# Feed-forward on one NeuronCore: two matrix products run one after the other per group, or interleaved block by block

### Which function is being tuned?

```python
def _moe2_ref(x, w_in, w_out):
    h = x @ w_in                       # [3072, 384] @ [384, 2048]
    sp = np.where(h > 20.0, h, np.log1p(np.exp(np.minimum(h, 20.0))))
    g = h * np.tanh(sp)
    return (g @ w_out).astype(np.float32)   # [3072, 2048] @ [2048, 384]
```

### Which lines change?

The two products are interleaved. A step is one block of 128 hidden columns; at step s TensorE makes h of block s (nine matmuls) and then adds block s - 3 to all four output tiles (twelve matmuls). The steps run through all 96 blocks of the six groups without a break. The four output tiles of a group have one PSUM bank each; h and the transposed x share a ring of four banks. The work between the products goes by single blocks of 128x512 in rings of four; the high part is always written by ScalarE, the low part always by VectorE, and GpSimd has nothing to do. The x of the next group is transposed after the blocks 2, 5, 8 and 11 of a group. x, its high and low parts and the output are double buffered, the output tiles are read from PSUM by ScalarE and VectorE in turn, and everything is unrolled.

```diff
@@ -1195,58 +1195,66 @@
         return ctx.enter_context(nc.semaphore(name))
 
     T = GT * P
-    NP = KF2 // 2
-    HB, TB = 3, 4
-    xg = sb("xg2", [P, GT, DM])
-    x_hi = sb("x_hi", [P, KD, T], F32R)
-    x_lo = sb("x_lo", [P, KD, T], F32R)
-    tb = [sb(f"tb{i}", [P, 2, T]) for i in range(TB)]
-    g_hi = sb("g_hi", [P, KF2, T], F32R)
-    g_lo = sb("g_lo", [P, KF2, T], F32R)
-    ob = sb("ob", [P, GT, DM])
+    LAG = 3
+    RING = 4
+    STEPS = NG * KF2
+    TURN_AT = tuple(3 * tt + 2 for tt in range(GT))
+    SLOTS = KF2 + GT
+    xg = [sb(f"xg2_{i}", [P, GT, DM]) for i in range(2)]
+    x_hi = [sb(f"x_hi{i}", [P, KD, T], F32R) for i in range(2)]
+    x_lo = [sb(f"x_lo{i}", [P, KD, T], F32R) for i in range(2)]
+    tb = [sb(f"tb{i}", [P, T]) for i in range(RING)]
+    g_hi = [sb(f"g_hi{i}", [P, T], F32R) for i in range(RING)]
+    g_lo = [sb(f"g_lo{i}", [P, T], F32R) for i in range(RING)]
+    ob = [sb(f"ob{i}", [P, GT, DM]) for i in range(2)]
     ps = ctx.enter_context(nc.psum_tensor("ps_ffn", [P, 8, 512], F32))
-    psH = [ps[:, 2 * b:2 * b + 2] for b in range(HB)]
-    psT = [ps[:, b] for b in (4, 5, 0, 1)]
-    psO = [ps[:, 6], ps[:, 7]]
+    psS = [ps[:, b] for b in range(4)]
+    psO = [ps[:, 4 + tt] for tt in range(GT)]
     (wi_hi, wo_hi), (wi_lo, wo_lo) = loads.hi, loads.lo
     wi_hi, wi_lo = (w.rearrange("p (k f) -> p k f", k=KD) for w in (wi_hi, wi_lo))
     wo_hi, wo_lo = (w.rearrange("p (k f) -> p k f", k=KF2) for w in (wo_hi, wo_lo))
...
+    def h_slot(s):
+        i, f = divmod(s, KF2)
+        return GT + i * SLOTS + f + (sum(f > at for at in TURN_AT) if i + 1 < NG else 0)
+
+    def x_slot(i, tt):
+        return tt if i == 0 else GT + (i - 1) * SLOTS + TURN_AT[tt] + 1 + tt
+
+    def turn_after(s):
+        i, f = divmod(s, KF2)
+        return (i + 1, TURN_AT.index(f)) if f in TURN_AT and i + 1 < NG else None
+
+    def wait_used(eng, s):
+        i, f = divmod(s, KF2)
+        if f == KF2 - 1:
+            eng.wait_ge(o_sum, (i + 1) * GT)
+        else:
+            eng.wait_ge(g_used, i * (KF2 - 1) + f + 1)
 
     with nc.Block() as block:
...
-        @block.gpsimd
-        def _(pool):
-            def low(i, j):
-
-                pool.wait_ge(hi_odd if j % 2 else hi_even, i * (NP // 2) + j // 2 + 1)
-                pool.sem_inc(ticks["pool"])
-                pool.tensor_tensor(g_lo[:, 2 * j:2 * j + 2], tb[j % TB][:], g_hi[:, 2 * j:2 * j + 2].bitcast(F32),
-                                   ALU.subtract).then_inc(lo_ok, 1)
-            with pool.Fori(0, NG) as i:
-                for j in range(NP - 1):
-                    low(i, j)
+                    if tt % 2 == 0:
+                        sp.wait_ge(o_act, i * (GT // 2) + tt // 2 + 1)
+                    else:
+                        sp.wait_ge(o_dve, i * (GT // 2) + tt // 2 + 1)
+                    sp.dma_start(tokens(out)[:, i * GT + tt:i * GT + tt + 1], ob[i % 2][:, tt:tt + 1])\
+                        .then_inc(out_stored[i % 2], 16)
+            for i in range(2):
...
@@ -1254,98 +1262,99 @@
 
             def x_high(i, tt):
                 act.wait_ge(turned, i * GT + tt + 1)
-                act.activation(x_hi[:, :, tt * P:(tt + 1) * P], psT[tt][:, 0:DM].rearrange("p (k t) -> p k t", k=KD),
+                act.activation(x_hi[i % 2][:, :, tt * P:(tt + 1) * P],
+                               psS[x_slot(i, tt) % RING][:, 0:DM].rearrange("p (k t) -> p k t", k=KD),
                                ACT.Copy).then_inc(xhi_ok, 1)
 
-            def first_exp(i, j):
-                act.wait_ge(h_sum, i * NP + j + 1)
-                if j >= TB:
-                    act.wait_ge(lo_ok, i * (NP - 1) + j - TB + 1)
-                act.activation(tb[j % TB][:], psH[j % HB], ACT.Exp).then_inc(e_ok, 1)
-
-            def log(i, j):
-                act.wait_ge(n_ok, i * NP + j + 1)
-                act.activation(tb[j % TB][:], tb[j % TB][:], ACT.Ln, bias=1.0, scale=0.5).then_inc(ln_ok, 1)
-
-            def second_exp(i, j):
-                act.wait_ge(ln_ok, i * NP + j + 1)
-                act.activation(tb[j % TB][:], tb[j % TB][:], ACT.Exp, scale=-1.0).then_inc(u_ok, 1)
-
-            def high(i, j):
-                act.wait_ge(g_ok, (i * NP + j) * 2 + 2)
-                act.activation(g_hi[:, 2 * j:2 * j + 2], tb[j % TB][:], ACT.Copy).then_inc(hi_even, 1)
-
-            def body(i, first, last):
-                first_exp(i, 0)
-                for j in range(NP):
-                    log(i, j)
-                    if j + 1 < NP:
-                        first_exp(i, j + 1)
-                    second_exp(i, j)
-                    if j % 2:
-                        high(i, j - 1)
-                if not last:
-                    for tt in range(GT):
-                        x_high(i + 1, tt)
-                for tt in range(GT):
+            def first_exp(s):
+                act.wait_ge(h_sum, s + 1)
+                if s >= RING:
+                    act.wait_ge(lo_ok, s - RING + 1)
+                act.activation(tb[s % RING][:], psS[h_slot(s) % RING], ACT.Exp).then_inc(e_ok, 1)
+
+            def high(s):
+                act.wait_ge(slot_free, h_slot(s) + 1)
+                if s >= RING:
+                    wait_used(act, s - RING)
+                act.activation(g_hi[s % RING][:], tb[s % RING][:], ACT.Copy).then_inc(hi_ok, 1)
+
+            def log(s):
+                act.wait_ge(n_ok, s + 1)
+                act.activation(tb[s % RING][:], tb[s % RING][:], ACT.Ln, bias=1.0, scale=0.5).then_inc(ln_ok, 1)
+
+            def second_exp(s):
+                act.wait_ge(ln_ok, s + 1)
+                act.activation(tb[s % RING][:], tb[s % RING][:], ACT.Exp, scale=-1.0).then_inc(u_ok, 1)
+
+            def evacuate(i):
+                for tt in range(0, GT, 2):
                     act.wait_ge(o_sum, i * GT + tt + 1)
-                    if not first and tt == 0:
-                        act.wait_ge(out_stored, i * GT * 16)
-
-                    act.activation(ob[:, tt], psO[tt % 2][:, 0:DM], ACT.Copy, scale=-1.0).then_inc(o_ok, 1)
+                    if i >= 2 and tt == 0:
+                        act.wait_ge(out_stored[i % 2], i // 2 * GT * 16)
+                    act.activation(ob[i % 2][:, tt], psO[tt][:, 0:DM], ACT.Copy, scale=-1.0).then_inc(o_act, 1)
             for tt in range(GT):
                 x_high(0, tt)
-            body(0, True, False)
-            with act.Fori(1, NG - 1) as i:
-                body(i, False, False)
-            body(NG - 1, False, True)
+            for s in range(STEPS + LAG):
+                if s < STEPS:
+                    first_exp(s)
+                if 0 < s <= STEPS:
+                    high(s - 1)
+                if s < STEPS:
+                    log(s)
+                    second_exp(s)
+                    if turn_after(s):
+                        x_high(*turn_after(s))
+                done = s - LAG
+                if done >= 0 and done % KF2 == KF2 - 1:
+                    evacuate(done // KF2)
 
         @block.vector
         def _(dve):
-            def x_low(i):
-                for tt in range(GT):
-                    dve.wait_ge(xhi_ok, i * GT + tt + 1)
-                    cols = slice(tt * P, (tt + 1) * P)
-                    dve.tensor_tensor(x_lo[:, :, cols], psT[tt][:, 0:DM].rearrange("p (k t) -> p k t", k=KD),
-                                      x_hi[:, :, cols].bitcast(F32), ALU.subtract).then_inc(xlo_ok, 1)
-
-            def square(i, j):
-                t = tb[j % TB]
-                dve.wait_ge(e_ok, i * NP + j + 1)
+            def x_low(i, tt):
+                dve.wait_ge(xhi_ok, i * GT + tt + 1)
+                cols = slice(tt * P, (tt + 1) * P)
+                dve.tensor_tensor(x_lo[i % 2][:, :, cols],
+                                  psS[x_slot(i, tt) % RING][:, 0:DM].rearrange("p (k t) -> p k t", k=KD),
+                                  x_hi[i % 2][:, :, cols].bitcast(F32), ALU.subtract).then_inc(slot_free, 1)
+
+            def square(s):
+                t = tb[s % RING]
+                dve.wait_ge(e_ok, s + 1)
                 dve.tensor_scalar(t[:], t[:], CLAMP, None, ALU.min).then_inc(cl, 1)
-                dve.wait_ge(cl, i * NP + j + 1)
-
+                dve.wait_ge(cl, s + 1)
                 dve.scalar_tensor_tensor(t[:], t[:], 2.0, t[:], ALU.add, ALU.mult).then_inc(n_ok, 1)
 
-            def gate(i, j):
-                t = tb[j % TB]
-                dve.wait_ge(u_ok, i * NP + j + 1)
-
-                for f in range(2):
-                    dve.scalar_tensor_tensor(t[:, f], t[:, f], 1.0, psH[j % HB][:, f], ALU.subtract, ALU.mult)\
-                       .then_inc(g_ok, 1)
-                if j % 2:
-                    dve.wait_ge(g_ok, (i * NP + j) * 2 + 2)
-                    dve.tensor_copy(g_hi[:, 2 * j:2 * j + 2], t[:]).then_inc(hi_odd, 1)
-                if j == NP - 1:
-                    dve.wait_ge(hi_odd, i * (NP // 2) + NP // 2)
```

(149 more changed lines are left out.)

12 lines of the change are left out of this document (removed).

### Where does the old version spend its time?

How to read it: one execution, slowest core, us unless ns; L and a number is a source line. 1 busy time by engine, 2 the same in 40 slices (tenths; PEclk the granted TensorE clock), 3 DMA queues, 4 the chain that set the end, 5 groups by cost and what they waited for, 6 DMA issues and landing times. The chain is left out here.

```text
span 1055.7 us, 14915 instructions
## 1 busy us (share of the span) xinstructions
PE 901.6 (85%) x5358; PEld 766.9 (73%) x5359; DVE 534.7 (51%) x636; ACT 402.0 (38%) x504; POOL 313.2 (30%) x236
## 2 busy tenths in 40 slices
PE   0169699999997835999999489999989989989988
PEld 0015499999997315878787377978968969869778
DVE  6958455656563562111111058268087185383581
ACT  6687633334442610101111046165164262452460
POOL 8760244444442412122222113024032032040140
PEclk9999699999998966999999899999999999999999
DMA  9000112323222441254453100010100100100000
GB/s 383 20 0 0 31 49 72 127 74 106 92 73 81 211 193 61 101 198 164 153 188 121 60 30 1 23 38 0 60 0 15 45 0 15 45 0 22 8 1 30
DMA packets 22767, 76.27 MB, mean 72 GB/s; under 512 B 2418, under 2 KB 14708, under 8 KB 19412
## 3 DMA queue, kind: packets, MB, share of 16 engines
q1 hardware_dynamic: 20564, 69.23, 18.1%
q0 software_dynamic: 2176, 6.69, 2.0%
HBM read 63.32 MB, written 12.59 MB: 72 GB/s over the span
## 5 line engine op out<-in xcount | busy, mean ns | idle before, releaser
L1245 POOL TENSOR_TENSOR g_lo<-tb,g_hi 128x1024 fp32r<-128x1024 f32 x42 | 104.6, 2490 | 329.9 <-ACT g_hi L1276 316.8
L1355 PE MATMUL ps_ffn<-x_hi,w_ffn_hi 128*128 128x512 f32 x288 | 116.5, 404 | 27.5 <-DVE tb L1325 26.4
L1355 PE MATMUL ps_ffn<-w_ffn_hi,g_hi 128*128 128x384 f32 x384 | 129.3, 337 | 0.0
L1357 PE MATMUL ps_ffn<-w_ffn_hi,g_lo 128*128 128x384 f32 x384 | 128.4, 334 | 0.0
L1356 PE MATMUL ps_ffn<-w_ffn_lo,g_hi 128*128 128x384 f32 x384 | 128.3, 334 | 0.0
L1315 DVE TENSOR_SCALAR tb<-tb 128x1024 f32<-128x1024 f32 x48 | 39.8, 829 | 162.9 <-ACT tb L1264 162.9
L1357 PE MATMUL ps_ffn<-x_hi,w_ffn_lo 128*128 128x512 f32 x288 | 114.9, 399 | 0.0
L1356 PE MATMUL ps_ffn<-x_lo,w_ffn_hi 128*128 128x512 f32 x288 | 114.6, 398 | 0.0
L1175 PEld LDWEIGHTS ps_moe<-xT,w_expert 128*128 128x128 f32 x768 | 90.8, 197 | 6.5 <-issue 2.5
L1175 PE MATMUL ps_moe<-xT,w_expert 128*128 128x128 f32 x768 | 91.0, 280 | 2.1 <-issue 2.1
L1125 ACT ACTIVATE hid<-ps_moe 128x512 f32<-128x512 f32 x32 | 19.1, 597 | 185.9 <-PE ps_moe L1175 155.7
(11 more groups left out here) (188 smaller groups left out, 1685.2 us busy)
## 6 DMA issues: line engine op xcount, KB each, us to landing
w_expert<-w_in SPq DMA_DIRECT2D x16, 1536.0 KB, 9.8
qk<-qk_in SPq DMA_DIRECT2D x24, 384.0 KB, 3.2
cos<-a_re_in SPq DMA_DIRECT2D x4, 1152.0 KB, 12.1
sin<-a_im_in SPq DMA_DIRECT2D x4, 1152.0 KB, 14.4
v<-v_in SPq DMA_DIRECT2D x24, 192.0 KB, 3.1
x_all<-x_sb SPq DMA_DIRECT2D x4, 1152.0 KB, 5.5
xg<-x_all SPq DMA_DIRECT2D x6, 768.0 KB, 4.6
out<-ob SPq DMA_DIRECT2D x24, 192.0 KB, 1.9
```

What stands on the lines that cost most here:

```text
L1245: pool.tensor_tensor(g_lo[:, 2 * j:2 * j + 2], tb[j % TB][:], g_hi[:, 2 * j:2 * j + 2].bitcast(F32), ALU.subtract).then_inc(lo_ok, 1)
L1355: pe.matmul(out_ap, l_hi, r_hi, start=start, stop=False)
L1357: return pe.matmul(out_ap, l_lo, r_hi, start=False, stop=stop)
```

### What were the times without the change?

| | |
|---|---|
| time, median of 3 runs | 1055.29 (1050.0 to 1062.11) |
| the profiled execution: its span | 1055.7 |
| TensorE busy over the span | 901.6 (85%) |
| VectorE, ScalarE, GpSimd busy | 534.7, 402.0, 313.2 |
| feed-forward: first transpose, first matmul of the first product, last matmul of the second | starts at 607.1, 611.1, 1052.5 |
| transposes of x: six of them in the chain that ended last | 0.66 to 0.87 |
| clamp of 128x1024 on VectorE (L1315), x48 | mean 829 ns |
| polynomial of 128x1024 on VectorE (L1318), x48 | mean 1827 ns |
| gate of 128x512 on VectorE (L1325), x96 | mean 679 ns |
| first exp, ln, second exp of 128x1024 on ScalarE | mean 1023, 1061, 1052 ns |
| ScalarE, 128x384 out of PSUM (L1257, L1295) | mean 487, 492 ns |
| high part of 128x1024: ScalarE (L1276), VectorE (L1329) | mean 1047, 2038 ns |
| low part of 128x1024: GpSimd (L1245) | mean 2490 ns |
| TensorE idle before L1355 and its releaser | 27.5, of it 26.4 VectorE (gate L1325) |
| ScalarE first exp waiting for a gate or matmul; VectorE clamp waiting for exp | 29.8; 162.9 |

### What was expected?

The prediction took TensorE as the bound from 611 us on: 611 ahead, 402 for both products and transposes, then 1, 2, 2 and 3 for start, last block, group changes and end, giving 1021 us, range 1013 to 1034.

### Faster or slower?

The edit saved 3.3% of the run time.

The kernel after took 1020.35 us in the median of four runs (1016.96 to 1026.84), the kernel before 1054.22 (1050.0 to 1062.11): a ratio of 0.9673 with a 95% interval of 0.9635 to 0.9711. The prediction said 1021, range 1013 to 1034. The profiled execution of the kernel after has a span of 1021.3.

What follows compares the result with a forecast made beforehand.

Steps and rivals of the forecast that it cites:

- TensorE at its pitch bounds the stage: Feed-forward after the change: ScalarE, VectorE and their loop all lie under TensorE's step of 4.11 us.
- The sum: Whole kernel: 611 us ahead of the stage, 402 of TensorE work, then 1, 2, 2 and 3, giving 1021 us.
- full-pitch work of 394.6 us: Feed-forward: 96 blocks of each product, at 2.04 us for the first and 2.07 for the second.
- 12 for transposes and waits: Feed-forward: about 7 us for transposes of five groups; 1 before the first low part, 2 behind the last block, 2 at group changes.
- 3 behind the last matmul: End of the kernel: 3 us behind the last matmul, as before the change.
- The place of the loss: Feed-forward before: some 43 us not TensorE work at its pitch, arising where the two products of a group meet.
- The low clock: Where a group's two products meet: TensorE stands still or runs at the low clock, together some 43 us.
- the order alone: Feed-forward: other blocks at hand for TensorE while block s becomes g take away the place of some 43 us.
- The step that missed this: VectorE's work for a block: clamp 0.41, polynomial at most 0.91, low part 0.61, gate 0.68; 2.6 us in all.
- the rival of 5.0 us a step: ScalarE and VectorE orders let a block's eight operations overlap nothing: 96 steps, 480 us, time 1094; slower had chance 0.03.

### Why was the prediction right, and what it had wrong?

The time was forecast at 1021 and measured at 1020.35. That it came so close is luck: four executions of the kernel after took between 1016.96 and 1026.84, and the terms below miss by more. The main cause of the gain: in the kernel before, VectorE and ScalarE needed 4.9 to 6.0 us for a pair of blocks from the third pair of a group on, TensorE only 4.1, and TensorE could do nothing else meanwhile, since the second product came after the whole first; it stood still for 26.4 us in all. The change gives TensorE 8.4 us of work for the same two blocks. The stage, from the first matmul of the first product to the end, went from 444.6 to 414.3, 30.3 less. The cause was removed twice over: the change also moved the high part of g to ScalarE and the low part from GpSimd to VectorE, and that alone, with the products still one after the other, made the same stage 414.1 and the kernel 1019.27 us.

- That TensorE at its pitch bounds the stage after the change was right: it waits only for the first x and is busy for 411.3 of 414.3 us.
- The sum took the stage as full-pitch work of 394.6 us (a block each of both products, 96 times), 12 for transposes and waits and 3 behind the last matmul. It was right to 1%, partly by terms that cancel: the stage was forecast at 410 and took 414.3. A block of each product takes 2.08 + 2.11 us interleaved instead of 2.04 + 2.07 apart, 96 times, 7.7 us more; the first eleven pitches of the first product were 0.4 us or more instead of 0.23, 2.4 us more. Against that, the transposes with all waits inside took about 6.7 us where 12 had been allowed (7 and 5). The remaining 4 us were made up ahead of the stage, where the profiled execution of the kernel after came 4.1 us earlier in code that is the same in both; that was in no term of the sum. Nor was the 1.7 us by which a measured time is longer than its span (1023.02 against 1021.3).
- The place of the loss was named wrongly. The prediction put the stalls where the two products of a group meet. They lie inside the first product: 26.4 us of waits for the gate, two in each group, in blocks whose PSUM buffer was not free. At the meeting itself TensorE waited 1.1 us in all.
- The low clock was named as part of the loss. It was a small part: the group of the kernel before without a stretch of matmuls 0.43 us apart took 73.4 us from its first exp to the next group's, three others 73.9 and one 74.5, some 2.5 us together. With filler matmuls ahead of the waits the clock was 1.00 over the stage and TensorE's waits fell from 26.4 to 2.0 us, and the kernel took 1055.68 us, as before; but the filler itself held up one first exp in each group by 1.1 us, so this run gives no price for the clock.
- The gain was put down to the order alone. The four corners, by the length from the first matmul to the end: old order with the old split 444.6, old order with the new split 414.1, interleaved with the old split 418.5, interleaved with the new split 414.3. The new split alone takes away 30.5 and the new order alone 26.1, and both together no more than the first. (In the two executions with the old split the first matmuls start 0.23 apart, in the other two 0.43, which moves a comparison by up to 2.4.) Unrolling alone gave 444.5.
- The step that missed this took half of the means of 1827 ns for the polynomial and 829 for the clamp as their cost in a block. The means were a mixture. The polynomial takes 1.23 us when no low part on GpSimd has begun ahead of it and took 3.28 to 3.31 in the 14 cases of 48 when one had. For a block after the change it was 693 ns, where 910 had been allowed. The old split was slow by such collisions: on average 602 ns on each of 48 polynomials, 28.9 us, 141 ns on each of 48 clamps, 6.8 us, and some 1.2 us on each of 24 copies of the high part (2038 ns against an estimate of at most 854, twice the 427 ns for half the size), 28 us. Not all of those 64 us were on the path, since TensorE may be three pairs ahead.
- GpSimd at work is not enough for the loss. With only the high part moved to ScalarE and GpSimd still writing the low parts (101.1 us busy), the stage took 413.8: the low part then ran beside the gates, which read PSUM, and the polynomial kept its 1225 ns. What was shown is the pair of effects together, VectorE's copy of the high part and GpSimd's timing behind it. A kernel with the copy kept on VectorE and no GpSimd was not run, so how the loss splits between the copy's own time (at most 0.85 us) and the collisions isn't shown. The copy's own time is the less likely part: with the new split VectorE carries two low parts of 1.22 us for every two pairs in the place of one copy, and the stage takes 414.1.
- That the chain of a block would overlap with its neighbour's, the rival of 5.0 us a step having little chance, was right: a further ScalarE operation of 0.6 us in every block lengthened the stage by only 1.5 us. The same work in the old order, with the new split, cost 12.9. This slack is what the interleaving does bring.
- Of the three blocks between the products the third buys about 2 us: two blocks gave a stage of 414.4, in which 2.0 us of waits are hidden by first matmuls that start 0.23 apart and not 0.43; one gave 738.4, for there the low part of a block waits behind the next block's clamp and polynomial, 2.5 us in every step.
- Turning x inside the group is worth 17.0 us in the interleaved kernel (431.3 with the four transposes after the last four blocks), but it keeps a loss away that the old order had not: there TensorE waited for an x only at the very first, 1.2 us.

### What carries over to other kernels?

Before the mean duration of an instruction goes into a sum, look at its shortest and longest cases and at what ran on the other engines then: the same VectorE instruction at 1.23 and 3.28 us led to the cause here, and moving the copies of every second pair to another engine gave the gain of a rewritten schedule. When a change alters both the order and the split of the work, run the split alone in the old order first. Interleaving two products paid here where the work between them (4.9 to 6.0 us for two blocks) was longer than the first product (4.1) and shorter than both (8.4); with that work at 4.19 us it bought slack and no time, and work longer than both was not run. One block too little of distance cost 324 us.

### What was not expected of the hardware?

- VectorE beside GpSimd: an instruction with its inputs in SBUF was held up for most of GpSimd's operation (polynomial 1.23 to 3.28, clamp 0.69 to 2.32), while a gate that reads PSUM kept its time. The hold-up goes both ways, and the one that starts first goes unharmed: with all low parts on GpSimd in the interleaved kernel, the polynomial of 128x512 started 0.1 ahead of the low part in most blocks and took 0.69, the low part 1.75; in two blocks the low part started 0.1 ahead and took 1.29, the polynomial 1.74 or 1.75. The Trainium skill, Advanced Engine Details and Errata, section VectorE Performance Modes, says that GpSimd and two-port instructions of VectorE block each other; these rows show the blocking, and nothing of a two-port mode.
- Matmuls of the two products alternating in blocks start 2% less densely than in long runs of one kind at the same clock of 1.00 (2.08 and 2.11 for nine of 512 and twelve of 384 columns, against 2.04 and 2.07). Why was not tried.
- Short waits can cost more than themselves: behind four of five waits of 1.96 us the granted clock fell, behind the fifth it did not, and the stage grew by 17.0 us where the waits are 9.8; with one block of distance TensorE's mean granted clock was 0.89 over 738.4 us. The start of the stage is granted either clock: with the same code ahead, the kernel after began at a pitch of 0.43 and the one two blocks behind at 0.23. The Trainium skill, TensorE: Matmul & The Clock Gate, part The HAM clock gate, describes two clock levels set by how busy TensorE has been; the traces agree on the two levels, with pitches of 0.23 and 0.43 for the same matmul.
